# Attention, expert layer and MLP: an order at the head of the last pair of heads, and pairs of thresholds made in one instruction

### What is the reference?

```python
# q, k, v: (4, 8, 576, 64)
scores = scale * np.matmul(q, k.transpose(0, 1, 3, 2))
thresh = np.max(scores, axis=-1, keepdims=True) - tau
scores = np.where(scores >= thresh, scores, -1000000000.0)
scores = scores - np.max(scores, axis=-1, keepdims=True)
attn = np.exp(scores)
attn = attn / (np.sum(attn, axis=-1, keepdims=True) + 1e-09)
out = np.matmul(attn, v)          # then (2304, 512) -> experts -> MLP
```

### What does the change do?

The order at the head of the last pair changes on PE and ACT: the tail of unit 8 of the pair before is turned after the scores of unit 1 and the turn of unit 6, and ACT copies it after the exponential of unit 0 and the copy of that turn. The other pairs keep their order there. On DVE, in every pair, one instruction over two columns makes the thresholds of units 0 and 1, after the maximum of unit 1; another makes those of units 3 and 4. Maxima and thresholds get 18 columns in place of 4, so that two units' columns always lie side by side.

```diff
-        neg_max = sb("neg_max", [P, 4])
-        thresh = sb("thresh", [P, 4])
+        neg_max = sb("neg_max", [P, 2 * UNITS])
+        thresh = sb("thresh", [P, 2 * UNITS])
...
+        def col_of(n, count=1):
+
+            return slice(n % (2 * UNITS), n % (2 * UNITS) + count)
...
                 scores(n)
                 if past and more:
                     turn_ends(p + 1)
-                if past:
                     turn_tail(n - 1)
                 scores(n + 1)
                 if past:
                     turn(n - 3)
+                    if not more:
+                        turn_tail(n - 1)
                     turn(n - 2)
...
-            def threshold(n):
-                b = n % 4
-                dve.wait_ge(nmax_ready, n + 1)
-                dve.tensor_scalar(thresh[:, b:b + 1], neg_max[:, b:b + 1], -1.0, minus_tau[:, 0:1], ALU.mult, ALU.add
-                                  ).then_inc(thr_ready, 1)
+            def threshold(n, count=1):
+                dve.wait_ge(nmax_ready, n + count)
+                dve.tensor_scalar(thresh[:, col_of(n, count)], neg_max[:, col_of(n, count)], -1.0, minus_tau[:, 0:1],
+                                  ALU.mult, ALU.add).then_inc(thr_ready, count)
...
                 row_max(n)
-                threshold(n)
                 row_max(n + 1)
+                threshold(n, 2)
                 mask(n)
-                threshold(n + 1)
                 mask(n + 1)
                 row_max(n + 2)
                 threshold(n + 2)
                 row_max(n + 3)
                 row_max(n + 4)
                 mask(n + 2)
-                threshold(n + 3)
-                threshold(n + 4)
+                threshold(n + 3, 2)
                 mask(n + 3)
                 mask(n + 4)
...
-                if past:
+                if past and more:
                     copy_turned_tail(n - 1)
                 exponent(n)
                 if past:
                     copy_turned(n - 3)
+                    if not more:
+                        copy_turned_tail(n - 1)
                 else:
                     copy_raw(p + 1, 0)
                 exponent(n + 1)
```

More of the change, by code:

```diff
@@ L1397, in row_max @@
                 dve.wait_ge(scores_ready, n + 1)
-                dve.tensor_reduce(neg_max[:, n % 4:n % 4 + 1], scores_of(n), AX.XY, ALU.max,
+                dve.tensor_reduce(neg_max[:, col_of(n)], scores_of(n), AX.XY, ALU.max,
                                   negate=True).then_inc(nmax_ready, 1)
-            def threshold(n):
-                b = n % 4
-                dve.wait_ge(nmax_ready, n + 1)
-                dve.tensor_scalar(thresh[:, b:b + 1], neg_max[:, b:b + 1], -1.0, minus_tau[:, 0:1], ALU.mult, ALU.add
-                                  ).then_inc(thr_ready, 1)
+            def threshold(n, count=1):
+                dve.wait_ge(nmax_ready, n + count)
+                dve.tensor_scalar(thresh[:, col_of(n, count)], neg_max[:, col_of(n, count)], -1.0, minus_tau[:, 0:1],
+                                  ALU.mult, ALU.add).then_inc(thr_ready, count)
             def mask(n):
                 p, w = divmod(n, UNITS)
-                b = n % 4
                 dve.wait_ge(exp_ready, n + 1)
                 dve.wait_ge(thr_ready, n + 1)
-                dve.scalar_tensor_tensor(out=by_halves(probs_of(n)), in0=scores_of(n), scalar=thresh[:, b:b + 1],
+                dve.scalar_tensor_tensor(out=by_halves(probs_of(n)), in0=scores_of(n), scalar=thresh[:, col_of(n)],
                                          in1=by_halves(probs_of(n)), op0=ALU.is_ge, op1=ALU.mult,
@@ L1797, in exponent @@
                 act.wait_ge(nmax_ready, n + 1)
-                act.activation(by_halves(probs_of(n)), scores_of(n), ACT.Exp, bias=neg_max[:, n % 4:n % 4 + 1]
+                act.activation(by_halves(probs_of(n)), scores_of(n), ACT.Exp, bias=neg_max[:, col_of(n)]
                                ).then_inc(exp_ready, 1)
```

### Where does the old version spend its time?

One profiled execution on the slowest core, in us unless ns is written; L12 is line 12 of the kernel. 1 busy time (PEld: TensorE's weight loads), 2 busy tenths in 40 slices (PEclk: granted clock), 3 DMA queues, 4 the chain that ended last, 5 costly groups with the idle time before them and its releaser, 6 DMA issues.

```text
span 1055.2 us, 18567 instructions
## 1 busy us (share of the span) xinstructions
PE 1030.5 (98%) x5944; PEld 875.4 (83%) x5945; DVE 694.0 (66%) x1539; ACT 473.0 (45%) x951; POOL 752.5 (71%) x660
## 2 busy tenths in 40 slices
PE   7999999999998999999999999999999999999996
PEld 6777777777776888888888889999999999999995
DVE  7888888888884322222232247987877777778775
ACT  6877878778763222222222233433333333333332
POOL 5675756757627968876997406888778787787885
PEclk9999999999998999999999999999999999999999
DMA  5555655655525735544663520010100100000000
GB/s 134 129 132 147 173 140 146 179 147 129 151 91 176 279 122 206 190 140 159 225 224 138 199 60 21 2 30 21 40 1 31 30 16 19 28 31 1 11 21 30
DMA packets 98184, 109.44 MB, mean 104 GB/s; under 512 B 62592, under 2 KB 62592, under 8 KB 97600
## 3 DMA queue, kind: packets, MB, share of 16 engines
q1 hardware_dynamic: 86880, 85.40, 27.6%
q10 hardware_dynamic: 8112, 12.88, 3.7%
q0 software_dynamic: 3120, 10.24, 2.6%
HBM read 67.42 MB, written 27.32 MB: 90 GB/s over the span
## 4 chain that ended last, share of the span: by engine, by line
PE 91%; DVE 2%; POOL 2%; issue 2%; DMA 2%; ACT 1%; POOLq 0%; ACTq 0%; DVEq 0%
PE ps L1310 19%; PE ps L1325 18%; PE ps L1291 12%; PE ps L1257 11%; PE ps L1028 8%; PE ps L1092 8%; PE ps L1067 6%; PE ps L1134 2%; PE ps L1273 2%; PE ps L1003 2%; POOL x_sorted L911 2%; PE ps L1078 1%; PE ps L1244 1%; PE ps L1301 1%; DMA y_ranked<-y_sb 1%
## 5 line engine op out<-in xcount | busy, mean ns | idle before, releaser
L950 POOL TENSOR_SCALAR x_sb<-h_sq 128x384 f32<-128x384 f32 x96 | 147.8, 1539 | 8.1
L1291 PE MATMUL ps<-ring,hT 128*128 x600 | 143.3, 394 | 0.6 <-DVE hT L1657 0.5
L705 POOL TENSOR_TENSOR ring<-x_sb,ring 128x2048 fp32r<-128x2048 f32 x30 | 138.1, 4603 | 2.5
L1257 PE MATMUL ps<-ring,xT 128*128 x576 | 137.2, 393 | 0.1
L1291 PEld LDWEIGHTS ps<-ring,hT 128*128 128x128 f32 x600 | 110.8, 188 | 23.3 <-issue 1.1
L947 POOL TENSOR_SCALAR poly<-h_sq 128x384 f32<-128x384 f32 x96 | 57.4, 598 | 101.1 <-ACT h_sq L1980 94.0
L1257 PEld LDWEIGHTS ps<-ring,xT 128*128 128x128 f32 x576 | 106.3, 188 | 21.2 <-issue 0.3
L1398 DVE TENSOR_REDUCE neg_max<-ps 128x1 f32<-128x576 f32 x144 | 107.1, 753 | 25.5 <-PE ps L1028 24.5
L1412 DVE SCALAR_TENSOR_TENSOR probs<-ps,thresh,probs 128x576 f32<-128x576 f32 x144 | 115.7, 812 | 4.0 <-ACT probs L1798 0.6
L1028 PE MATMUL ps<-k_hl,q_dup 128*128 128x288 f32 (+1 forms) x640 | 116.1, 312 | 1.6 <-DVE probs L1412 1.6
L949 POOL TENSOR_TENSOR poly<-poly,h_sq 128x384 f32<-128x384 f32 x96 | 104.6, 1090 | 8.0
(11 more groups left out here) (233 smaller groups left out, 1806.6 us busy)
## 6 DMA issues: line engine op xcount, KB each, us to landing
x_sb<-in_moe_w_dram SPq DMA_DIRECT2D x26, 1024.0 KB, 5.8
q_dup<-q_dup SPq DMA_DIRECT2D x30, 288.0 KB, 3.1
y_ranked<-y_sb ACTq DMA_DIRECT2D x25, 256.5 KB, 3.4
x_sorted<-y_sb SPq DMA_DIRECT2D x12, 514.0 KB, 4.3
xs<-x_sorted ACTq DMA_DIRECT2D x22, 257.0 KB, 2.8
k_hl<-k_low SPq DMA_DIRECT2D x30, 160.0 KB, 2.5
v_in<-in_v_dram SPq DMA_DIRECT2D x32, 128.0 KB, 2.5
raw_early<-in_moe_w_dram SPq DMA_DIRECT2D x16, 256.0 KB, 3.3
```

Source lines behind the costliest of these rows:

```text
L705: pool.tensor_tensor(ring[:, low:low + CHUNK], raw, ring[:, high:high + CHUNK].bitcast(F32), ALU.subtract).then_inc(w_ready, 1)
L950: pool.tensor_scalar(is_large[:, b, :], h_sq[:, b, :], T_SQ, None, ALU.is_ge).then_inc(large_ready, 1)
L1257: mm = pe.matmul(psS[:, 0, n, :], rows_in[:, px, c * P:(c + 1) * P], ring[:, bass.ds(lo + (pw * SLOT + c * F + n * 512), 512)], start=(c = ...
L1291: mm = pe.matmul(place, hT[:, px, c * P:(c + 1) * P], ring[:, bass.ds(lo + (pw * SLOT + DC * F + c * DM), DM)], start=(c == 0 and px + pw ...
```

### What were the times without the change?

| what | value |
|---|---|
| time, median of 3 | 1056.91 us |
| profiled execution: its own time / its span | 1057.01 / 1055.2 us |
| busy share of the span: PE, DVE, ACT, POOL | 98%, 66%, 45%, 71% |
| chain that ended last, share by engine | PE 91%, DVE 2%, POOL 2%, issue 2%, DMA 2% |
| granted TensorE clock, share of full | 0.995 |
| weighing of part 0 on the chain, pair 13, 14 and 15 | starts at 268.98, 287.84, 306.68 us |

### Did it help?

The changed kernel takes 1067.71 us (median of 4 runs, 1067.24 to 1070.43) against 1056.93 us (now also the median of 4): 10.8 us slower. The profiled execution took 1068.13 us, with a span of 1066.3 us. TensorE's granted clock is 0.996 against 0.995, and its busy time 1031.3 us against 1030.5: the work is the same, waits were added.

The account below looks back on a forecast made before the run. The prediction took TensorE to bound the attention stage, at 18.86 us a pair. It summed 1056.9 + 3.9 (14 pairs) + 0.2 (first pair) - 0.7 (last pair) = 1060.3 us, between 1057.0 and 1062.0.

Parts of the forecast that it names:

- the side: Whole kernel: forecast slower than 1056.9 us, at 1060.3 us; chances slower 0.70, same 0.18, faster 0.12.
- TensorE sets the pace; a stall is paid in every pair.: Attention stage: TensorE works almost without a gap, 18.86 us a pair; stalls in its order cost every pair, DVE savings elsewhere nothing.
- The mask moves by 0.42 us, and 0.28 stays: 3.9 us for 14 pairs.: Pairs 1 to 14: unit 0's mask 0.42 us later, unit 3's scores 0.44; about 0.28 stays, 3.9 us in all.
- The threshold behind the maximum takes what a threshold takes.: Units 0 and 1: threshold starts 0.03 us after the maximum, mask follows threshold by 0.31 us.
- The thresholds of units 3 and 4 save a tenth of a us, off the path.: Units 3 and 4: merging their thresholds saves a tenth of a us on DVE, without effect on the kernel's time.
- About 0.7 us of the last pair's gap comes back.: Last pair: unit 1's scores and one turn fill TensorE's 1.42 us wait for POOL's division; about 0.7 us regained.
- The first pair may add 0.2 us.: First pair: may cost 0.2 us more, on top of the 3.9 us for pairs 1 to 14.

### Why was the prediction wrong: the side was right, and half the cost was not in the sum?

The kernel became 10.8 us slower (1056.93 to 1067.71 us), not the 3.4 that were forecast. The main cause is that a two-column threshold on VectorE waits for a POOL instruction that is in progress, or starts at nearly the same moment: it then lasts up to 1.35 us in place of 0.22, and the masks behind it, which TensorE waits for, come late. With POOL alone held back, so that no such threshold lasted over 0.27 us, the same kernel took 1061.78 us: 5.9 of the 10.8 us are these waits. The other 4.9 are the later mask of unit 0, less the gain in the last pair.

- **"TensorE sets the pace; a stall is paid in every pair." Right.** How late the mask of unit 0 starts and what a pair costs go together:

| kernel | mask of unit 0 starts after the start of unit 1's maximum | pair |
|---|---|---|
| before | 0.68 us | 18.86 us |
| new order, thresholds of one column | 0.98 | 19.03 |
| the same, waiting for both maxima | 1.11 | 19.16 |
| two columns, POOL held back | 1.19 | 19.25 |
| two columns behind a POOL subtraction | 2.31 | 20.38 |

  A pair grows by the delay less 0.11 to 0.13 us. The prediction had put that absorbed part at 0.44 - 0.28 = 0.16, the time for which the turn behind had stood still before, so this step held.

- **"The mask moves by 0.42 us, and 0.28 stays: 3.9 us for 14 pairs." The right mechanism, sized too small.** With POOL held back the mask moves by 1.19 - 0.68 = 0.51 and a pair costs 0.39, which makes 5.5 us. The prediction let the threshold start 0.03 us after the maximum's end, as a one-column one does (0.79 after its start; measured again when two one-column thresholds waited for both maxima). For those the estimate was good: the mask moved by 0.43 us, a pair cost 0.30, and the kernel took 1060.6 us in its one run, against the 1060.3 that were forecast. A two-column threshold starts 0.86 after the maximum's start and lasts 0.23 in place of 0.21. Of the 0.39 us, 0.17 are the order itself (one-column thresholds, 1058.98 us), 0.13 the wait for the second maximum, and 0.09 the two columns.

- **"The threshold behind the maximum takes what a threshold takes." The step that failed.** The 0.31 us from threshold to mask came from rows of one-column thresholds, and was carried over to an instruction that no trace had yet shown. One-column thresholds do not wait for POOL: with them in the new places all 144 lasted 0.19 to 0.22 us, 38 of them wholly inside a POOL instruction. Two-column ones do: 13 of 32 lasted 0.94 to 1.35 us. The Trainium skill has the rule for this: "VectorE: DVE Perf Modes", section "Mode 2×_2P — use both read ports for one tensor", lets a VectorE instruction with a single source and its output in SBUF use a second read port, and "SBUF — State Buffer", section "Who interferes with whom", says that this port pair is shared with GpSimd and is an exclusive lock. The trace agrees: every threshold that lasted over 0.9 us ends within 0.03 us of the end of a POOL instruction. The Trainium skill's "Vector Engine (DVE) Microarchitecture Reference", section "5.1 Performance modes — why throughput varies by op and dtype", adds that two elements with one source in SBUF already run in that mode; here two columns wait and one doesn't, while the mode itself is shown in no row.

- **"The thresholds of units 3 and 4 save a tenth of a us, off the path." Wrong, for the same reason.** Nine of them waited for POOL, and their pairs took 19.59 us where 19.25 would do. With only these two merged and the old order kept for units 0 and 1, four of sixteen waited, each of these pairs took 0.71 us more, and the kernel took 1059.11 us against 1056.33 with the last pair's order alone and no merging. The prediction looked at what the instruction saves, and not at what lay beside it on POOL: in the trace of before, a POOL subtraction starts 0.03 to 0.06 us behind this place in 11 of the 16 pairs.

- **"About 0.7 us of the last pair's gap comes back." Right.** With the new order of the last pair alone, that pair shrank by 0.69 us, from 18.84 to 18.15, and the kernel took 1056.33 us against 1057.32, ratio 0.9988. In the changed kernel the wait for POOL's division went from 1.42 to 0.29 us, and a wait of 0.34 us for the copy of the tail came behind it, as foreseen.

- **"The first pair may add 0.2 us." Right in kind.** From the first maximum to the first weighing the pair took 12.70 us in place of 12.57, 0.13 more. The weighing itself starts 0.34 us earlier (23.75 to 23.41 us) because that first maximum, ahead of every threshold, starts 0.47 earlier; it does so (0.39) with the last pair's order alone, too. Why is open.

By the medians the parts add up: 1057.3 before, -1.0 with the last pair's order, +2.65 for the order on VectorE with one-column thresholds, +2.8 for two columns that wait for both maxima, +5.9 for the waits for POOL: 1067.7 us. What decides which engine goes first when both start within 0.1 us is not shown to the end. In the changed kernel the three thresholds of units 0 and 1 that lost had POOL start 0.043 to 0.045 us behind them, and the eleven that got through had it start 0.054 to 0.071 behind.

### What carries over to other kernels?

Putting two small instructions into one is not a saving of one issue: the joint one waits for the later of both inputs, stands ahead of the first of both users, and may wait for an engine that the single ones do not wait for; ask first what each of its users waits for, and on which engine the slack is. Before an instruction on VectorE grows from one column to more, with input and output in SBUF, look at what GpSimd runs at that moment: here a 0.22 us instruction became 1.35 us. When a group's mean in the profile is far from the shortest of its instructions, look at where each one ends; an end that falls together with another engine's names the wait.

### What did the runs show of the hardware?

A wait of VectorE for GpSimd is shown as duration, not as idle time: the 30 two-column thresholds between 24 and 325 us count 20.5 us of busy time in the changed kernel and 6.8 us with POOL held back, and the idle time before them is 1.6 us in both. So VectorE looked busier with fewer instructions (701.9 us for 1507 against 694.0 us for 1539). In the changed kernel the wait reaches to the end of the POOL instruction in progress and no further: where POOL ran two subtractions in a row, the threshold got through after the first (it ended at 272.97 us; the first subtraction ended at 272.95, the second started at 273.02). The width of the operand decides whether there is such a wait: of the one-column thresholds of the kernel before, 77 of 144 ran wholly inside a POOL instruction, and none lasted longer than 0.22 us. A POOL instruction need not have started first by the records: three thresholds waited for one that is shown to start 0.043 to 0.045 us behind them.
